# Gate and row-sum scaling moved from the transposed output to the exponentials, on GpSimd

## The diff under test

GpSimd multiplies each unit's exponentials in `pr`, in place, by gate over row sum (two `tensor_scalar` instructions per unit) before TensorE transposes them. VectorE forms the 128x2 scale for every unit with three small operations. The wide scale, its transposes, their copy and the product are gone, as are the buffers `pwide`, `zb` and `yf`; the high and the low part are read from PSUM. In every list the scores of unit u+2 come ahead of the transposes of unit u, and the row maxima of u+2 ahead of the copy of u. The gates of the first batch are normalised, and the first unit scaled, ahead of the loop. The weight pieces of GpSimd stand between the scalings.

```diff
         NW = NU // 2
         negmax = sb("negmax", [P, NU, 2])
         rowsum = sb("rowsum", [P, NU, 2])
-        pscale = sb("pscale", [P, NW, 2, 2])
-        pwide = [sb(f"pwide{r}", [P, 2, 2, EH]) for r in range(2)]
+        pscale = sb("pscale", [P, NU, 2])
 
         class Region:
 
...
         order += [("att", 0), ("att", 1)]
         for u_ in range(NU + 3):
             if u_ < NU:
-                order += [("prT", u_, 0), ("prT", u_, 1)]
                 if u_ + 2 < NU:
                     order.append(("att", u_ + 2))
+                order += [("prT", u_, 0), ("prT", u_, 1)]
                 order += fill[u_]
             if u_ % 2 == 0 and u_ >= 4:
                 order += [("x2", n) for n in x2_after(u_ // 2 - 2)]
             if u_ % 2 == 0 and 2 <= u_ <= NU:
-                order += [("zb", u_ // 2 - 1), ("pv", u_ // 2 - 1)]
+                order.append(("pv", u_ // 2 - 1))
             order += mix.get(u_, [])
         X2_LAST = x2_after(NW - 1)[-1]
         order += h1_order[TM:]
...
                     piece_lo(first_at[t])
                 if t + 2 in first_at:
                     piece_load(pool, first_at[t + 2])
-            for j in range(N_FIRST, NPIECE):
-                piece_lo(j)
+            def scale_rows(u_):
+
+                pool.wait_ge(pscale_ok, u_ + 1)
+                for k_, i, c0 in unit_tiles(u_):
+                    cols = slice(c0, c0 + (i + 1) * P)
+                    last = nc.gpsimd.tensor_scalar(pr[u_ % 2][:, cols], pr[u_ % 2][:, cols], pscale[:, u_, k_:k_ + 1],
+                                                   None, ALU.mult)
+                last.then_inc(pr_scaled, 1)
+                pool.wait_ge(pr_scaled, u_ + 1)
+
+            scale_rows(0)
+            for u_ in range(NU + 3):
+                if u_ + 1 < NU:
+                    scale_rows(u_ + 1)
+                for j in piece_at.get(u_, []):
+                    piece_lo(j)
 
         @block.scalar
         def _(act):
...
                 nc.scalar.activation(prT[u_ % RT][:, 4:UC, :], ps[:, 0:(UC - 4) * P].rearrange("p (a t) -> p a t", t=P),
                                      ACT.Copy).then_inc(free(key), 1)
 
-            def zb_evac(w):
-                ps = wait_filled(act, ("zb", w))
-                if w >= 2:
-                    after_read(act, ("pv", w - 2))
-                nc.scalar.activation(zb[w % 2][:, :, :], ps[:, 0:2 * P].rearrange("p (a t) -> p a t", t=P), ACT.Copy)\
-                    .then_inc(free(("zb", w)), 1)
-
             def y_hi(w):
-                after_read(act, ("pv", w))
+                ps = wait_filled(act, ("pv", w))
                 if x2_after(w) and x2_after(w - 2):
                     after_pe(act, ("x2", x2_after(w - 2)[-1]))
-                nc.scalar.activation(y_parts(w)[0], yf[w % 2][:, :, :], ACT.Copy).then_inc(y_hi_ok, 1)
+                nc.scalar.activation(y_parts(w)[0], ps[:, 0:2 * P].rearrange("p (a t) -> p a t", t=P), ACT.Copy)\
+                    .then_inc(y_hi_ok, 1)
 
             def x2_hi(n):
                 ps = wait_filled(act, ("x2", n))
...
             after_read(act, ("xT", NT - 1))
             softmax_exp(0)
+            gate_exp(0)
             for u_ in range(NU + 3):
                 if u_ + 1 < NU:
                     softmax_exp(u_ + 1)
-                if u_ % 2 == 1 and u_ >= 3:
-                    y_hi((u_ - 3) // 2)
-                if u_ == 0:
-                    gate_exp(0)
                 if u_ < NU:
                     prT_evac(u_)
                     for key in fill[u_]:
...
                     for n in x2_after(u_ // 2 - 2):
                         x2_hi(n)
                 if u_ % 2 == 0 and 2 <= u_ <= NU:
-                    zb_evac(u_ // 2 - 1)
+                    y_hi(u_ // 2 - 1)
                 for key in mix.get(u_, []):
                     if key[0] == "tok1":
                         h1_hi(key)
...
                 nc.vector.tensor_copy(prT[u_ % RT][:, 0:4, :],
                                       ps[:, 0:4 * P].rearrange("p (a t) -> p a t", t=P)).then_inc(free(key), 1)
 
-            def prob_scale(w):
-
-                after_read(dve, ("att", 2 * w))
-                after_read(dve, ("att", 2 * w + 1))
-                p = units[2 * w][1]
-                nc.vector.tensor_scalar(pscale[:, w, :, :], rowsum[:, 2 * w:2 * w + 2, :], 1e-9, None, ALU.add)\
-                    .then_inc(pstep, 1)
-                dve.wait_ge(pstep, 2 * w + 1)
-                nc.vector.reciprocal(pscale[:, w, :, :], pscale[:, w, :, :]).then_inc(pstep, 1)
-                dve.wait_ge(pstep, 2 * w + 2)
-                if w >= 2:
-                    after_pe(dve, ("zb", w - 2))
-                for k_ in range(2):
-                    n = pair_rows(w)[k_]
-                    last = nc.vector.tensor_tensor(pwide[w % 2][:, k_, :, :],
-                                                   pscale[:, w, :, k_:k_ + 1].to_broadcast([P, 2, EH]),
-                                                   gate[:, n, 2 * p:2 * p + 2].unsqueeze(2).to_broadcast([P, 2, EH]),
-                                                   ALU.mult)
-                last.then_inc(pscale_ok, 1)
-
-            def y_scale(w):
-
+            def prob_scale(u_):
+
+                after_read(dve, ("att", u_))
+                b, p, tp, e = units[u_]
+                nc.vector.tensor_scalar(pscale[:, u_, :], rowsum[:, u_, :], 1e-9, None, ALU.add).then_inc(pstep, 1)
+                dve.wait_ge(pstep, 2 * u_ + 1)
+                nc.vector.reciprocal(pscale[:, u_, :], pscale[:, u_, :]).then_inc(pstep, 1)
+                dve.wait_ge(pstep, 2 * u_ + 2)
+                nc.vector.tensor_tensor(pscale[:, u_, :], pscale[:, u_, :], gate[:, tile_slice(u_ // 2), 2 * p + e],
+                                        ALU.mult).then_inc(pscale_ok, 1)
+
+            def y_lo(w):
                 ps = wait_filled(dve, ("pv", w))
-                after_read(dve, ("zb", w))
-                if w >= 2:
-                    dve.wait_ge(y_lo_ok, w - 1)
-                nc.vector.tensor_tensor(yf[w % 2][:, :, :], ps[:, 0:2 * P].rearrange("p (a t) -> p a t", t=P),
-                                        zb[w % 2][:, :, :], ALU.mult).then_inc(free(("pv", w)), 1)
-
-            def y_lo(w):
-                after_read(dve, ("pv", w))
                 dve.wait_ge(y_hi_ok, w + 1)
                 hi, lo = y_parts(w)
-                rest(lo, yf[w % 2][:, :, :], hi, y_lo_ok)
+                nc.vector.tensor_tensor(lo, ps[:, 0:2 * P].rearrange("p (a t) -> p a t", t=P), as_f32(hi), ALU.subtract)\
+                    .then_inc(free(("pv", w)), 1)
 
             x2_count = [0]
 
...
             softmax_max(0)
             softmax_max(1)
             gates_rank(0)
+            gates_norm(0)
+            prob_scale(0)
             for u_ in range(NU + 3):
-                if u_ - 1 in GATES_AT:
+                if u_ - 1 in GATES_AT[1:]:
                     gates_norm(GATES_AT.index(u_ - 1))
-                if u_ % 2 == 1 and u_ < NU:
-                    prob_scale(u_ // 2)
+                if u_ + 1 < NU:
+                    prob_scale(u_ + 1)
+                if u_ + 2 < NU:
+                    softmax_max(u_ + 2)
                 if u_ < NU:
                     prT_evac(u_)
-                if u_ % 2 == 1 and u_ >= 3:
-                    y_lo((u_ - 3) // 2)
-                if u_ + 2 < NU:
-                    softmax_max(u_ + 2)
                 for key in fill.get(u_, []):
                     if key[0] == "qkproj":
                         qk_lo(key)
...
                     for n in x2_after(u_ // 2 - 2):
                         x2_lo(n)
                 if u_ % 2 == 0 and 2 <= u_ <= NU:
-                    y_scale(u_ // 2 - 1)
+                    y_lo(u_ // 2 - 1)
                 for key in mix.get(u_, []):
                     if key[0] == "tok1":
                         h1_lo(key)
...
                 elif kind == "prT":
                     _, u_, g = key
                     if g == 0:
-                        after_read(pe, ("att", u_))
+                        pe.wait_ge(pr_scaled, u_ + 1)
                     ps = claim(key)
                     lo, hi = (0, 4) if g == 0 else (4, UC)
                     for j in range(lo, hi):
...
                                                         prT[(2 * w + e) % RT][:, c0 // P + j, :], start=(j == 0),
                                                         stop=(j == i), skip_group_check=True)
                     last.then_inc(full(key), 1)
-                elif kind == "zb":
-                    w = key[1]
-                    pe.wait_ge(pscale_ok, w + 1)
-                    ps = claim(key)
-                    for k_ in range(2):
-                        src = pwide[w % 2][:, k_, :, :].rearrange("q e d -> q (e d)")
-                        last = nc.tensor.transpose(ps[:, k_ * P:(k_ + 1) * P], src, ident[:, :])
-                    last.then_inc(full(key), 1)
                 elif kind == "x2":
```

(8 more changed lines are left out.)

## What the kernel has to compute

```python
for e in range(E):
    q = x @ wq[e]; k = x @ wk[e]; v = x @ wv[e]
    scores = scale * (q @ k.transpose(0, 2, 1))
    scores = np.where(causal, -1000000000.0, scores)
    scores = scores - scores.max(-1, keepdims=True)
    a = np.exp(scores)
    a /= a.sum(-1, keepdims=True) + 1e-09
    ye = a @ v @ wo[e]
    for kk in range(K):
        mask = topk[:, :, kk] == e
        out += mask[..., None] * w[:, :, kk:kk + 1] * ye
```

## Baseline

| what | before |
|---|---|
| median of 3 runs | 409.48 us (402.83 to 410.75) |
| profiled execution: its span | 408.5 us |
| TensorE matmuls busy | 353.1 us, 86% |
| VectorE busy | 212.6 us, 52% |
| ScalarE busy | 181.3 us, 44% |
| GpSimd busy | 78.6 us, 19% |
| mean granted TensorE clock | 0.975 |

### Profiler output for the unedited kernel

How to read it: one execution, slowest core, us unless ns; L and a number is a source line. 1 busy time by engine, 2 the same in 40 slices (tenths; PEclk the granted TensorE clock), 3 DMA queues, 4 the chain that set the end, 5 groups by cost and what they waited for, 6 DMA issues and landing times. The chain is left out here.

```text
span 408.5 us, 6739 instructions
## 1 busy us (share of the span) xinstructions
PE 353.1 (86%) x2464; PEld 313.8 (77%) x2464; DVE 212.6 (52%) x446; ACT 181.3 (44%) x455; POOL 78.6 (19%) x78
## 2 busy tenths in 40 slices
PE   0466698788967899999987798899999999999996
PEld 0345586677956789898876587898999999999996
DVE  8724646787565877768788644363122321132222
ACT  4538446958444776756756633352111111111110
POOL 8225248554000111100053423000000000000000
PEclk9999888999999999999998799999999999999999
DMA  7995969784032412403033211000000100010001
GB/s 229 277 230 159 193 164 255 206 219 133 1 74 81 117 40 47 111 2 77 1 97 94 64 43 55 0 2 2 0 2 0 65 1 0 2 37 30 0 2 64
DMA packets 28560, 32.42 MB, mean 79 GB/s; under 512 B 1904, under 2 KB 23424, under 8 KB 28528
## 3 DMA queue, kind: packets, MB, share of 16 engines
q1 hardware_dynamic: 27328, 28.52, 26.2%
q10 hardware_dynamic: 864, 1.97, 1.5%
q0 software_dynamic: 336, 1.51, 1.4%
HBM read 26.83 MB, written 2.02 MB: 71 GB/s over the span
## 5 line engine op out<-in xcount | busy, mean ns | idle before, releaser
L1234 DVE SCALAR_TENSOR_TENSOR rT_lo<-psB,rT_hi 128x512 fp32r<-128x512 f32 x36 | 24.9, 692 | 96.3 <-ACT rT_hi L881 96.3
L881 ACT ACTIVATE rT_hi<-psB 128x512 fp32r<-128x512 f32 x36 | 21.6, 599 | 102.7 <-PE psB L1245 102.7
L1270 PE MATMUL psS<-qbd,kq 104*128 104x256 f32 x96 | 30.4, 472 | 24.4 <-DMA vone<-in_v 24.4
L1493 PE MATMUL psS<-w_ch_hi,rT_lo 128*128 128x320 f32 x144 | 44.5, 309 | 0.0
L1493 PE MATMUL psS<-w_ch_lo,rT_hi 128*128 128x320 f32 x144 | 44.4, 309 | 0.0
L1270 PEld LDWEIGHTS psS<-qbd,kq 104*128 104x128 f32 x96 | 21.2, 231 | 30.2 <-issue 15.6
L1493 PE MATMUL psS<-w_ch_hi,rT_hi 128*128 128x320 f32 x144 | 44.3, 308 | 0.0
L1245 PE MATMUL psB<-uT_hi,w_ch_hi 128*128 128x512 f32 x108 | 42.4, 393 | 0.0
L1245 PE MATMUL psB<-uT_lo,w_ch_hi 128*128 128x512 f32 x108 | 42.4, 393 | 0.0
L795 ACT ACTIVATE pr<-psS,negmax 128x768 f32<-128x768 f32 (+5 forms) x48 | 30.1, 638 | 15.2 <-issue 8.7
L1245 PE MATMUL psS<-ks,qs 128*128 128x512 f32 (+3 forms) x128 | 30.1, 361 | 0.8 <-ACT logit L765 0.8
(11 more groups left out here) (209 smaller groups left out, 800.0 us busy)
## 6 DMA issues: line engine op xcount, KB each, us to landing
gb<-g_dram SPq DMA_DIRECT2D x12, 512.0 KB, 6.6
kq<-in_k_q SPq DMA_DIRECT2D x24, 160.0 KB
knat<-in_kn SPq DMA_DIRECT2D x12, 256.0 KB
ks<-ks SPq DMA_DIRECT2D x8, 384.0 KB, 5.2
vone<-in_v SPq DMA_DIRECT2D x12, 164.0 KB
qbd<-in_q SPq DMA_DIRECT2D x24, 80.0 KB
sig<-in_og ACTq DMA_DIRECT2D x6, 320.0 KB, 6.0
raw<-in_w_ch SPq DMA_DIRECT2D x6, 320.0 KB, 2.9
```

Source lines behind the costliest of these rows:

```text
L881: nc.scalar.activation(rT[t % RR][0][:, :], ps[:, :], ACT.Relu).then_inc(rT_hi_ok, 1)
L1234: nc.vector.scalar_tensor_tensor(rT[t % RR][1][:, :], ps[:, :], 0.0, as_f32(rT[t % RR][0][:, :]), ALU.max, ALU.subtract).then_inc(free(key ...
L1270: last = nc.tensor.matmul(ps[:, 2 * P * a:2 * P * (a + 1)], kq[t % RA][0:BLK, 0, a, :], qbd[t % RA][0:BLK, a, :, :].rearrange("p two t -> ...
L1493: last = nc.tensor.matmul(ps[:, 512 * (a % 2):512 * (a % 2) + D], lw, rw, start=(m == 0 and j == 0), stop=(m == CM - 1 and j == 2))
```

## Forecast, written ahead of the run

TensorE was taken to set the attention stage's pace while projections fill its queue, VectorE in the last third. Transposes -3.5, VectorE -5 and start +3.5 sum to -5 us: 404.5 us, range 396 to 414.

## Measured

New time over old: 1.0464, so slower.

The changed kernel takes 425.79 us (median of 4 runs, 423.7 to 431.58) against 408.4 us for the kernel before in the same comparison: ratio 1.0464, 95% interval 1.0363 to 1.0564. Slower by 4.6% where 404.5 us was forecast.

What follows compares the result with a forecast made beforehand.

Steps and rivals of the forecast that it cites:

- the price of the pass: GpSimd's one-source pass over 896 columns per unit: about 1.2 us with two starts, less than a unit lasts.
- its sum for the loop of a unit: Attention stage: exponentials, small VectorE operations and row maxima form a loop of about 3.3 us, below 4.7, so not binding.
- The start: First transposes must wait for ranking, gate, scale and GpSimd, about 4 us, of which 3.5 count as lost.
- The gains: Attention stage: 3.5 us off TensorE without the scale's transposes, 5 us off VectorE in the last third.
- the 3.5 us for the transposes: Attention stage: TensorE loses 24 transposes of the scale, 287 ns each; pipelining hides half, so 3.5 us gained.
- the VectorE term: Last third of attention: wide scale and product dropped, about 1.5 us off each of three or four pairs, 5 us.
- The rival: GpSimd's passes make VectorE's small SBUF operations wait, 1.2 us more in 20 units, about 421 us; slower by over 2%: 0.14.

## Review

### Why the prediction was wrong

**The main cause.** The multiplication of the exponentials on GpSimd takes 2.81 us per unit of 896 columns (2206 ns for 768 columns, 604 for 128), not the 1.2 us forecast, and it stands between exponentials and transposes in every one of 24 units. With the multiplication left out, and all else of the change kept, the kernel took 399.6 us, ratio 0.980 to the kernel before; with it 425.8 us, ratio 1.046. The loss is all its own, some 27 us (22 to 32), and it hides a gain of 2%.

The traces show where the time went. Each row is one profiled execution, in us. The stage is cut where the value products of three pairs of units start on TensorE, since these stand at the same place of its list in all of these kernels:

| kernel | first scores to pair 0 (units 0 to 2) | to pair 6 (units 3 to 14) | to pair 11 (units 15 to 23) | to the end | sum (rounded) |
|---|---|---|---|---|---|
| before | 17.2 | 58.5 | 45.9 | 162.7 | 284.2 |
| changed | 26.5 | 63.2 | 51.9 | 161.2 | 302.8 |
| changed, without the multiplication | 19.7 | 59.9 | 37.4 | 161.1 | 278.0 |
| changed, two-tensor form of it | 22.0 | 60.1 | 46.3 | 161.1 | 289.5 |
| before, new order of the lists alone | 19.7 and 18.6 | 59.4 and 59.4 | 39.0 and 38.9 | 162.6 and 162.6 | 280.7 and 279.5 |

The multiplication costs 6.9 us at the start, 3.3 in the middle and 14.5 in the last nine units, 24.8 in all. Ahead of the first scores the code is the same, and yet they started anywhere from 119.4 to 127.0 us in these traces: much of the scatter of whole times arises there.

**The step that failed: the price of the pass.** The prediction took it from GpSimd's mask pass over 1024 columns in 1156 ns and called both one-source passes. That was a row of another operation. In one kernel with three forms side by side, GpSimd needed 2.51 ns per column to multiply by a constant, 1.67 to multiply two tensors, and 0.82 to copy; the mask pass needs 1.1. The same result by the two-tensor form took 411.3 us, ratio 1.012, so the form of one instruction was half of the loss. The Trainium skill, GPSIMD Engine Reference, section "Engine selection", has one-input operations on GpSimd at roughly line rate and two-input ones about twice slower than VectorE. For these multiplications on GpSimd the trace shows the reverse order: the one-input form, 2.5 ns per column, was slower than the two-input form, 1.67. A nearer row was in the profile before: GpSimd's subtraction for a weight piece, 768 columns in 1832 ns, 2.4 ns per column with its start. With that price the pass would have been put at 2.1 us per unit, still too low, but no longer small beside a unit of 4.7.

**The second part of that step: GpSimd isn't free in the last third.** The forecast compared the pass alone with the length of a unit, and its sum for the loop of a unit (3.3 us; the terms named add up to 3.1) had no term for GpSimd. From unit 15 on GpSimd also splits weight pieces, 1.5 to 1.8 us each, nearly one per unit. The timeline of the kernel after, GpSimd alone:

```profile
228.72 1.82 POOL L601 TENSOR_TENSOR w_ch_lo<-raw,w_ch_hi 128x768 fp32r<-128x768 f32 x1
231.13 2.79 POOL L666 TENSOR_SCALAR pr<-pr,pscale 128x768 f32<-128x768 f32 x2 [0.59 <-DVE pscale L1126]
234.00 1.82 POOL L601 TENSOR_TENSOR w_ch_hi<-raw,w_ch_hi 64x768 fp32r<-64x768 f32 x1
235.92 2.79 POOL L666 TENSOR_SCALAR pr<-pr,pscale 128x768 f32<-128x768 f32 x2
238.79 1.83 POOL L601 TENSOR_TENSOR w_ch_lo<-raw,w_ch_hi 128x768 fp32r<-128x768 f32 x1
241.21 2.79 POOL L666 TENSOR_SCALAR pr<-pr,pscale 128x640 f32<-128x640 f32 x2 [0.59 <-DVE pscale L1126]
```

Pass and piece, twice: 10.1 us for two units (231.13 to 241.21), 9.2 of them GpSimd's work, where the kernel before took 8.8 (its scale of successive pairs at 208.20 and 217.06 us) and the one without the multiplication about 7. With units 15 to 23 left unscaled the kernel took 412.1 us, ratio 1.0146, so these nine units hold about 13 of the 27 us by the times, 14.5 by the traces. With a third buffer and the softmax a unit further ahead, so that waits go and GpSimd's work stays, the kernel took 425.9 us, no less. Its last nine units were 4 us shorter, with GpSimd at 4.78 us per unit and next to no gap; its middle was 8 us longer, as TensorE now waited for score slots.

**The start was foreseen, and too cheap.** Forecast were 4 us of wait with 3.5 lost. Ranking, gate and scale took until 134.3 us in the trace, and GpSimd's 2.8 us came on top: first transposes 6.2 us later, counted from the first scores. By the first value products the kernel was 9.3 us behind, and 2.5 of these are there without the multiplication. With the first two units unscaled, and the gates back behind the first transposes, the kernel took 422.2 us, ratio 1.032, about 6 us less by times whose intervals overlap and 8 us less by the traces. The granted TensorE clock in the two windows from 127 to 147 us was 0.78 and 0.70, against 1.00 before, behind a stretch in which TensorE was busy 3.75 of 10 us; at the start it lost time at the half level (1.2 of 2.4 GHz) as well as by waiting.

**The middle.** Units 3 to 14 took 63.2 us with the multiplication and 59.9 without, 3.3 us. There GpSimd is busy 4.9 to 7.8 of 10 us, not the limit by throughput, and TensorE's waits ahead of the transposes end with GpSimd. Two other kernels with the 2.8 us form in these units, those with the first two or the last nine left unscaled, took 63.2 us as well. With the two-tensor form, 1.9 us per unit, it was 60.1 us, and 61.0 where VectorE scaled the units around them: the shorter pass hides nearly whole, and the longer one doesn't. That this is latency is likely, not shown; which chain of waits it lengthens stays open. Moving ScalarE's rounding out of the chain from value product to exponentials changed nothing that can be told (425.7 us).

**The gains: right in the sum, wrong in the place.** Forecast: 3.5 us for TensorE's transposes of the scale and 5 us for VectorE in the last third, 8.5 in all. The kernel without the multiplication came out 2.0% (1.3 to 2.8%) below the kernel before, 8 us (5 to 11) with the later start already paid. But the last nine units gave 8.5 us (45.9 to 37.4), and the new order of the lists, put alone on the kernel before, gave 7 of them (39.0), with the wide scale and VectorE's long operations still there (its 128x4 operation still took 1.33 us). The prediction had no term for the order. Of the 3.5 us for the transposes the middle, where TensorE is busiest, shows nothing (59.9 us against 59.4 with the order alone). The removal of the wide scale is left with about 1.5 us there and 1.5 after it, so the VectorE term was too large and the sum right by luck. In whole times the order alone showed no gain that can be told (405.1 against 407.3 and 406.9 against 407.7 us), as its middle and start cost 2 to 3 us and the runs scatter.

**The rival named the right engine, not the main mechanism.** It said that GpSimd's passes hold VectorE's small operations, 1.2 us in 20 units, 421 us. Such holds are there. VectorE in the kernel after:

```profile
229.59 0.98 DVE L1122 TENSOR_SCALAR pscale<-rowsum 128x2 f32<-128x2 f32 x1 [0.73 <-ACT pr L806]
230.60 0.17 DVE L1124 RECIPROCAL pscale<-pscale 128x2 f32<-128x2 f32 x1
230.80 0.16 DVE L1126 TENSOR_TENSOR pscale<-pscale,gate 128x2 f32<-128x2 f32 x1
```

The first operation on two columns takes 0.98 us and ends at 230.57, when GpSimd's piece of 228.72 us ends (230.54); undisturbed it takes 0.17. The Trainium skill, SBUF — State Buffer, section "Who interferes with whom", says that `tensor_scalar` in VectorE's two-port mode and a GpSimd operation exclude each other for the whole instruction; the trace agrees. But the three small operations took 22.0 us in all with the multiplication and 14.8 without: 7.2 us of holds, not 24, too little for the loss. Multiplying on VectorE instead, GpSimd being left the weight pieces only, took 413.1 us: about 1 us per unit (621 ns for 768 columns, 349 for 256) cost 14 us over no pass at all. So a pass over the exponentials costs on either engine, and per us more on VectorE (14 us for some 22 us of work, against 27 for 67), which was busy 7.0 to 9.6 of 10 us there.

**Could it have been had cheaper?** With the scale folded into TensorE's second operand as a diagonal, no pass is left, and yet 415.6 us: a float32 product of a 128x128 block needed two instructions where a transposition needs one, seven blocks in 1.78 instead of 0.98 us, and TensorE was busy 10 of 10 us in the window read. VectorE on the first two and the last nine units with GpSimd's two-tensor form between took 409.5 us against 407.7, ratio 1.002. The kernel before scales 256 columns of output per two units where the change scales 1792 of exponentials: seven times the elements, and none of the places tried had the time spare. What the traces point to is the new order with the scaling left where it was; a gain in whole time isn't shown for it.

### What to carry to other kernels

Price an operation from a row of the same operation on the same engine; "one source, elementwise" was no class on GpSimd, where four forms ran from 0.8 to 2.5 ns per column. Before work is moved to an idle engine, add what it already does in that very stretch, and ask how many more elements are scaled at the new place. An engine that is idle on average is no free engine once each unit must pass through it. Give every part of a change a term of its own, a mere reordering too: here the order held most of a gain that was put down to VectorE.

### What the runs showed of the hardware

- GpSimd, float32, in place, 128 partitions: multiplication by a constant or a factor per partition 2.5 ns per column, two-tensor multiplication with a broadcast factor 1.67, copy 0.82, mask (`affine_select`) about 1.1 with its start. The two-tensor form of the same multiplication was a third faster than the one-tensor form (1467 against 2206 ns for 768 columns).
- VectorE's same multiplication: (621 - 349) / 512 = 0.53 ns per column.
- A two-tensor operation that writes 256 columns of diagonals took 615 ns on GpSimd and 425 ns on VectorE.
- TensorE: a float32 product of a 128x128 block with a 128x128 operand is two instructions and takes 1.8 times a transposition of it (1.78 against 0.98 us for seven). The Trainium skill, TensorE: Matmul & The Clock Gate, section "Terms", has the transposition mode 4 times faster for FP32. It doesn't say than what; against this product the ratio was 1.8.
